# The code for other limits as a loop over the two batches

### Which function is being tuned?

```python
batch, n_heads, seq, head_dim = (2, 8, 768, 64)
n_sink, window = (4, 128)
...
keep = is_sink | in_window                  # attention, softmax over keep
a = softmax(where(keep, scale * q @ k.T, -1e9)); x = a @ v
theta = x @ w_theta                         # first layer
zr, zi = x * cos(theta), x * sin(theta)
y = w_tok_r @ zr + w_tok_i @ zi
u = x + y
x = u + maximum(u @ w_ch, 0)
h = maximum(x @ w_in, 0)                    # second layer
u, v = h[..., :d_ff // 2], h[..., d_ff // 2:]
v_s = w_spatial @ layernorm(v) + b_spatial
out = (u * v_s) @ w_out
```

### What does the change do?

In the body of the `If`, which stands inside a loop over the four pairs, the Python loop over the two batches becomes a loop of the engine, on ScalarE, VectorE and TensorE. Two addresses that hung on the batch are now taken from a register. The `If`, its condition and the code around it stay. SyncE's part keeps its unrolled pair of batches.

```diff
--- before.py
+++ after.py
@@ -676,7 +676,7 @@
 
             with act.If(by_general > 0):
                 with act.Fori(0, PAIRS) as n:
-                    for b in range(2):
+                    with act.Fori(0, 2) as b:
                         m = (2 * n + b) * TILES
                         act.wait_ge(s_g_load, 64 * (2 * n + b) + 64)
                         act.activation(g_q_t[:, :], g_q_raw[:, :], ACT.Copy, scale=SCALE).then_inc(s_g_q, 1)
@@ -690,7 +690,7 @@
                                 act.activation(g_p_t[:, :, :].rearrange("p (g s) t -> p g (s t)", g=2),
                                                banks[2][:, :, 0:HALFSEQ], ACT.Copy).then_inc(s_g_ptc, 1)
                             act.wait_ge(s_g_xtr, m + i + 1)
-                            act.activation(x_t[:, bass.ds(n, 1), b * SEQ + i * P:b * SEQ + (i + 1) * P],
+                            act.activation(x_t[:, bass.ds(n, 1), bass.ds(b * SEQ + i * P, P)],
                                            tr_ps[:, 0:P].rearrange("p (o n) -> p o n", o=1), ACT.Copy).then_inc(s_g_xt, 1)
                 act.wait_ge(s_g_free, GT * PAIRS + 1)
 
@@ -996,7 +996,7 @@
 
                 dve.tensor_scalar(g_sink[:, :], g_sink[:, :], 0.0, None, ALU.is_gt).then_inc(s_g_free, 1)
                 with dve.Fori(0, PAIRS) as n:
-                    for b in range(2):
+                    with dve.Fori(0, 2) as b:
                         m = (2 * n + b) * TILES
                         for i in range(TILES):
 
@@ -1033,7 +1033,7 @@
                                                   ALU.mult).then_inc(s_g_norm, 1)
                             dve.wait_ge(s_g_norm, 6 * (m + i) + 6)
                             dve.wait_ge(s_g_xt, m + i + 1)
-                            dve.tensor_copy(x_sb[:, b * TILES + i, bass.ds(n * P, P)], g_x[:, i, :]).then_inc(s_g_free, 1)
+                            dve.tensor_copy(x_sb[:, bass.ds(b * TILES + i, 1), bass.ds(n * P, P)].rearrange("p o d -> p (o d)"), g_x[:, i, :]).then_inc(s_g_free, 1)
                 dve.wait_ge(s_g_free, GT * PAIRS + 1)
 
                 for j in range(6):
@@ -1317,7 +1317,7 @@
 
             with pe.If(by_general > 0):
                 with pe.Fori(0, PAIRS) as n:
-                    for b in range(2):
+                    with pe.Fori(0, 2) as b:
                         m = (2 * n + b) * TILES
                         pe.wait_ge(s_g_load, 64 * (2 * n + b) + 64)
                         pe.wait_ge(s_g_q, 2 * n + b + 1)
```

### Where does the old version spend its time?

How to read it: one execution, slowest core, us unless ns; L and a number is a source line. 1 busy time by engine, 2 the same in 40 slices (tenths; PEclk the granted TensorE clock), 3 DMA queues, 4 the chain that set the end, 5 groups by cost and what they waited for, 6 DMA issues and landing times.

```text
span 415.4 us, 6857 instructions
## 1 busy us (share of the span) xinstructions
PE 402.7 (97%) x2600; PEld 358.3 (86%) x2600; DVE 213.4 (51%) x433; ACT 172.3 (41%) x440; POOL 188.0 (45%) x135
## 2 busy tenths in 40 slices
PE   3999999999899999999999999999999999999996
PEld 2788888887688999999999888888888899999885
DVE  6678777766779954223227474165064022323221
ACT  4687878785675353223220153152233310101220
POOL 4958888985004779686442000000000565433442
PEclk9999999999999999999999999999999999999999
DMA  7668564100001200130000610000021000000222
GB/s 255 229 214 297 192 211 138 52 2 2 8 0 24 80 0 2 55 149 0 2 0 2 227 41 1 0 2 0 0 53 48 0 2 0 0 0 13 90 101 101
DMA packets 9987, 26.89 MB, mean 65 GB/s; under 512 B 1248, under 2 KB 2528, under 8 KB 9952
## 3 DMA queue, kind: packets, MB, share of 16 engines
q1 hardware_dynamic: 8592, 22.24, 15.3%
q0 software_dynamic: 1072, 4.19, 3.0%
q10 hardware_dynamic: 288, 0.00, 0.0%
HBM read 23.28 MB, written 3.15 MB: 64 GB/s over the span
## 4 chain that ended last, share of the span: by engine, by line
PE 94%; DVE 2%; ACT 1%; DMA 1%; issue 1%; SPq 0%; DVEq 0%
PE ps L1181 25%; PE ps L1183 25%; PE ps L1182 25%; PE ps L1232 7%; PE ps L1204 5%; PE ps L1214 3%; PE ps L1259 1%; PE ps L1252 1%; DMA k_raw<-in_k_t 1%; PE ps L1216 1%; ACT probs L576 0%; DVE ps L891 0%; DVE neg_max L896 0%; DVE q_lo L853 0%; DVE p_d L903 0%
## 5 line engine op out<-in xcount | busy, mean ns | idle before, releaser
L1181 PE MATMUL ps<-tok_hi,zl 128*128 128x384 f32 x192 | 64.2, 334 | 0.0
L1183 PE MATMUL ps<-tok_hi,zh 128*128 128x384 f32 x192 | 64.1, 334 | 0.0
L1182 PE MATMUL ps<-tok_lo,zh 128*128 128x384 f32 x192 | 64.1, 334 | 0.0
L576 ACT ACTIVATE probs<-ps,neg_max 128x132 f32<-128x132 f32 (+1 forms) x96 | 35.6, 387 | 15.7 <-DVE neg_max L896 14.7
L1073 DVE TENSOR_TENSOR x_t<-ps,x_t 128x768 f32<-128x768 f32 x16 | 15.3, 956 | 51.1 <-PE ps L1183 51.0
L548 POOL DMA_DIRECT2D wo_raw<-in_moe_w_out x1 | 0.8, 791 | 85.2 <-PE ps L1183 85.2
L1181 PEld LDWEIGHTS ps<-tok_hi,zl 128*128 128x128 f32 x192 | 36.0, 188 | 0.3 <-issue 0.2
L1182 PEld LDWEIGHTS ps<-tok_lo,zh 128*128 128x128 f32 x192 | 36.0, 188 | 0.0
L1183 PEld LDWEIGHTS ps<-tok_hi,zh 128*128 128x128 f32 x192 | 36.0, 188 | 0.0
L543 POOL TENSOR_TENSOR vl<-vn_sb,vh 128x768 fp32r<-128x768 f32 x8 | 19.6, 2449 | 35.8 <-ACT vh L773 35.8
L1183 PE MATMUL ps<-sp_hi,vh 128*128 128x384 f32 x96 | 32.1, 334 | 0.0
(11 more groups left out here) (144 smaller groups left out, 1099.8 us busy)
## 6 DMA issues: line engine op xcount, KB each, us to landing
tok_raw<-in_w_tok SPq DMA_DIRECT2D x6, 768.0 KB, 6.6
v_raw<-in_v_p SPq DMA_DIRECT2D x8, 384.0 KB, 3.1
out<-o_sb SPq DMA_DIRECT2D x12, 256.0 KB, 2.0
k_raw<-in_k_t SPq DMA_DIRECT2D x7, 394.0 KB, 5.1
q_raw<-in_q_t SPq DMA_DIRECT2D x7, 384.0 KB, 3.4
sp_raw<-in_w_sp SPq DMA_DIRECT2D x3, 768.0 KB, 6.2
in_raw<-in_moe_w_in POOLq DMA_DIRECT2D x1, 2048.0 KB, 8.0
v_sink<-in_v_s SPq DMA_DIRECT2D x8, 128.0 KB, 3.1
```

The lines of the kernel that those rows point to most:

```text
L576: act.activation(probs[:, m // 2 % 2, cols, h], s_ps[m % 2][:, h, cols], ACT.Exp, bias=neg_max[:, m % 2, h:h + 1], accum_out=sums[:, m % G ...
L1181: pe.matmul(dst, w_lo, m_hi, start=first, stop=False)
L1182: pe.matmul(dst, w_hi, m_lo, start=False, stop=False)
L1183: return pe.matmul(dst, w_hi, m_hi, start=False, stop=last)
```

### How long did it take before?

| what | us |
|---|---|
| median of 3 runs | 417.47 |
| lowest, highest | 417.38, 420.62 |
| the profiled execution: its time | 417.22 |
| the profiled execution: its span | 415.4 |
| TensorE matmuls busy | 402.7 |
| VectorE busy | 213.4 |
| ScalarE busy | 172.3 |
| GpSimd busy | 188.0 |

### Did it help?

The edit hardly moved the run time (-0.44%).

The changed kernel took 415.58 us (median of 8 runs, 414.81 to 415.71), the kernel before 417.4 us beside it (median of 8, 416.25 to 420.62). The ratio is 0.9956, with a 95% interval of 0.9939 to 0.9973: 1.1 to 2.5 us faster. One of the 28 runs of the kernel before that stand beside the first four experiments took 2248.41 us; it is in that median, which it does not move, and in no ratio. The profiled execution spans 413.9 us where before spans 415.4 us.

What follows compares the result with a forecast made beforehand. The prediction took TensorE to bound the kernel, busy 402.7 of 415.4 us. From 417.47 us it took off 0.1 us for the nearer jump target, giving about 417.4 us, with a range of 416.2 to 418.2 us.

Steps and rivals of the forecast that it cites:

- TensorE bounds the kernel, nothing executed changes, and the most to gain is the idle piece of 1.45 us: Whole kernel: TensorE busy 402.7 of 415.4 us, rewritten instructions jumped over; a nearer target gives at most 1.45 us.
- The piece lies between the last product ahead of the branch and the first behind it: TensorE at the branch: the 1.45 us idle is what the engine pays to come out behind the skipped code.
- The far target is still far, so the gain is 0.1 us: TensorE's jump: half of a body of several hundred instructions remains to be skipped, so only 0.1 us is gained.
- The other engines' gaps give nothing, since the first z tile has a slack of 3.37 us: VectorE's 2.42 us gap at its branch: shortening it gives nothing, growth by 1 or 2 us costs nothing.
- The smaller code moves later instructions, and TensorE's later loops could meet a worse place, at 1.45 us: Strongest case for a slowdown, in TensorE's later loops: a second gap of 1.45 us, giving 418.9 us.

Runs made afterwards that it cites:

- the first four experiments: Batch loop on TensorE alone: 415.73 us; on ScalarE and VectorE alone: 417.03 us; changed kernel plus 252 dead instructions: 415.7 us; plus 120: 415.63 us.

### Why the prediction missed the gain

**The main cause.** The kernel became faster because the shorter skipped body on TensorE moved the code behind the branch away from the end of a page of 256 instructions. Before, TensorE came out of the jump (landed) 15 instructions ahead of a page's end, ran six matmuls, and stood still for 1.45 us; after the change it lands 71 ahead and does not stop. That the positions of the page ends are right is inferred, from where TensorE stopped and from the size of the instruction packets. The effect of the place is measured. The kernel before with 60 dead instructions more in that body, and nothing else changed, took 415.49 us against 416.85 us (ratio 0.9965 [0.9949, 0.9980]); the changed kernel padded with 56 dead instructions, to land 15 ahead again, took 416.89 us against 416.85 us (0.9996 [0.9982, 1.0011]). That some text was made a loop had no worth of its own.

**How the stall comes about.** Three kernels stopped: the one before, the one with ScalarE's and VectorE's bodies alone as loops, and the padded one that lands 15 ahead. Around the branch, TensorE's queue for instructions fetches one packet of 16 KB some 3 us before the first matmul behind the branch (104.83 and 107.89 us in the kernel before), and a second one only after that matmul has started, at 107.99 us. From the first matmul to the one after the stop are 110.86 - 107.89 = 2.97 us, room for 2.97 / 0.227 = 13.1 matmuls, or about 26 instructions. TensorE had six matmuls, so 7.1 x 0.227 = 1.61 us were lost; the profile's 1.45 us of idle time is shorter, as a matmul is recorded with 0.39 us. The stop ends behind the second packet in all three: that packet took 1.38, 0.99 and 0.93 us, and TensorE went on 1.49, 1.32 and 1.33 us after its end. That the first packet holds the landing and the second the page after it is inferred from these times, not seen in the trace. None of the kernels measured, the two compared here and six with parts of the change or with dead code, stood still at the landing itself by more than 0.1 us. The Trainium skill says in "Runtime: NRT & Kernel Launch", section "Instruction fetch mechanics", that code is fetched in 16 KiB blocks, in sequence, and that a taken branch whose target is not in the current two pages forces a fetch before execution goes on. By that rule the trace agrees on the size, 16 KB a packet, and on a fetch for every landing here, at 104.4 to 105.2 us (107.9 in the one execution that ran 3 us late as a whole). The stall itself was not at that fetch but at the second one.

**"TensorE bounds the kernel, nothing executed changes, and the most to gain is the idle piece of 1.45 us": right, but for 0.16 us.** The busy times agree within 0.1 us, and the idle piece of 1.45 us, which cost 1.6 us, is what went. The interval of the measured gain, 1.1 to 2.5 us, holds it.

**"The piece lies between the last product ahead of the branch and the first behind it": wrong.** It was read as the price of coming out behind the skipped code. It stood six matmuls further on. ScalarE's row which waits for the last product ahead of the branch starts at 108.09 us, and the piece only at 109.42 us. Both times stood in the rows of the kernel before, and the 1.33 us between them are the six matmuls.

**"The far target is still far, so the gain is 0.1 us": wrong, and this is the step that failed.** It made the price a matter of distance. A skip of 733 instructions cost the full price, and skips of 797, 929 and 1305 cost nothing. What decides is how much of the page is left behind the landing. The term that was put at 0.1 us is the whole piece, 1.45 us in the profile and 1.6 us in the pace of the matmuls.

**"The other engines' gaps give nothing, since the first z tile has a slack of 3.37 us": right.** With the loop on ScalarE and VectorE alone the kernel took 417.03 us against 417.0 us, and with it on TensorE alone 415.73 us.

**"The smaller code moves later instructions, and TensorE's later loops could meet a worse place, at 1.45 us": the mechanism was near and the sign was not.** Place is what decides, though behind the landing and not in the later loops, and it was the kernel before that had the bad one. Its price was already in the profile. The predicted 417.4 us left this out, and so did the range: with the most that the prediction allowed for, 417.47 - 1.45 = 416.02 us, the time is already below its lower end of 416.2 us. Measured were 415.58 us.

### What carries over to other kernels?

An idle piece that the profile puts down to nothing but issue, a few matmuls behind a taken branch, can be a page's end close behind the landing. Count the matmuls between the branch and the piece before calling it the price of the jump. Then try some dead code inside the skipped body before rewriting anything: here 60 instructions gave all of the 1.4 us. A gain of this kind belongs to a place and not to the rewrite, and the next change anywhere ahead of the landing can take it back. For a chance, as an estimate from these rows: TensorE went on 2.4 to 3.0 us after its first matmul behind the landing, which is 11 to 13 matmuls of 0.227 us with their loads, so with the two waits some 23 to 28 of the 256 places cost anything. Between 15 and 71 instructions left, nothing was measured.

### What did the runs show of the hardware that was not expected?

- A jump over 1305 instructions (84 KB) cost TensorE nothing that the trace shows, when its landing had enough code left in its page. The packet taken to hold its landing was requested 3.1 us before the first matmul there.
- The same alignment gave idle pieces of 1.45, 1.09 and 0.90 us in three kernels, one execution each. The traces say what differs: from the start of the first matmul behind the branch, the second packet was requested 0.10, 0.40 and 0.11 us later, it took 1.38, 0.93 and 0.99 us, and TensorE went on 1.49, 1.33 and 1.32 us behind its end. Why a packet takes 0.9 or 1.4 us was not tried.
- VectorE's gap at its branch was 2.42 us before, 2.25 us in the changed kernel and 2.46 us with the loop on ScalarE and VectorE alone, where its skipped body is as in the changed kernel, 194 of 420 instructions shorter. So the gap does not follow the length of the body; whether that gap is its landing or a page's end was not tried, since it has slack.
